# Second products that lag from inside layer one, weight sums placed one unit later, and the last unit's second products written bank by bank

**Trace summary.** The page is one execution under the profiler, slowest core; times in us unless marked ns, Lnnn a source line. Parts: engine busy times, 40 slices in busy tenths (PEclk is TensorE's granted clock), DMA queues, the critical chain, the costliest instruction groups (busy, mean ns, idle before and its releaser), DMA issues.

```text
span 1016.7 us, 11856 instructions
## 1 busy us (share of the span) xinstructions
PE 999.5 (98%) x4387; PEld 824.2 (81%) x4387; DVE 751.0 (74%) x775; ACT 733.8 (72%) x1015; POOL 170.4 (17%) x179
## 2 busy tenths in 40 slices
PE   8999999999999999999989999999999999999997
PEld 6988788888888888888868878878888887888885
DVE  4767578677777766844567788887888878878785
ACT  5766676767867777766676787778777778677763
POOL 2403143322432310001101101100110110110000
PEclk9999999999999999999999999999999999999999
DMA  7434234244244150054330011110200201100112
GB/s 201 105 70 84 53 79 108 93 110 119 109 103 109 38 150 1 1 193 153 135 140 1 1 42 22 21 43 1 42 8 35 42 0 40 30 13 1 22 21 39
DMA packets 160605, 65.45 MB, mean 64 GB/s; under 512 B 142754, under 2 KB 150052, under 8 KB 160548
## 3 DMA queue, kind: packets, MB, share of 16 engines
q1 hardware_dynamic: 152516, 48.02, 19.6%
q0 software_dynamic: 3584, 15.73, 4.1%
q10 hardware_dynamic: 4448, 0.95, 0.5%
HBM read 40.70 MB, written 23.99 MB: 64 GB/s over the span
## 4 chain that ended last, share of the span: by engine, by line
PE 92%; DVE 3%; ACT 2%; issue 1%; DMA 1%; POOL 0%; SPq 0%; DVEq 0%; ACTq 0%
PE S L1102 48%; PE U L1086 39%; PE U L1053 4%; DVE H L887 1%; DVE G L892 1%; DVE VF L848 1%; DMA extra<-in_f_logit_dram 1%; ACT G L617 1%; ACT keep L570 0%; DVE H L874 0%; DMA extra<-in_moe_w_in_dram 0%; DVE H L866 0%; PE S L1038 0%; ACT sent L627 0%; ACT extra L587 0%
## 5 line engine op out<-in xcount | busy, mean ns | idle before, releaser
L1102 PE MATMUL S<-G,W_down 128*128 128x512 f32 (+2 forms) x2304 | 568.5, 388 | 1.6 <-DVE G L892 1.4
L1102 PEld LDWEIGHTS S<-G,W_down 128*128 128x128 f32 x2304 | 432.7, 188 | 90.9 <-DVE G L892 3.3
L1086 PE MATMUL U<-VF,W_up 128*128 128x512 f32 (+1 forms) x1848 | 462.9, 390 | 5.2 <-DVE H L874 2.7
L1086 PEld LDWEIGHTS U<-VF,W_up 128*128 128x128 f32 x1848 | 345.6, 188 | 81.5 <-issue 5.1
L570 ACT ACTIVATE keep<-U 128x512 f32<-128x512 f32 (+1 forms) x352 | 208.7, 593 | 227.0 <-PE U L1086 227.0
L892 DVE TENSOR_TENSOR G<-H,G 128x1024 fp32r<-128x1024 f32 (+3 forms) x208 | 240.8, 1158 | 104.2 <-ACT G L617 103.6
L617 ACT ACTIVATE G<-H 128x1024 fp32r<-128x1024 f32 (+3 forms) x208 | 200.5, 986 | 6.3 <-DVE H L887 3.5
L887 DVE SCALAR_TENSOR_TENSOR H<-H,extra 128x1024 f32<-128x1024 f32 (+1 forms) x96 | 115.9, 1212 | 48.6 <-ACT extra L597 39.5
L874 DVE TENSOR_TENSOR H<-U,keep 128x1024 f32<-128x1024 f32 (+1 forms) x88 | 107.2, 1219 | 50.9 <-ACT keep L570 50.3
L866 DVE TENSOR_TENSOR H<-U,keep 128x1024 f32<-128x1024 f32 (+1 forms) x88 | 106.8, 1213 | 38.0 <-PE U L1086 34.6
L581 ACT ACTIVATE H<-H 128x1024 f32<-128x1024 f32 x80 | 84.4, 1055 | 0.0
(11 more groups left out here) (78 smaller groups left out, 381.5 us busy)
## 6 DMA issues: line engine op xcount, KB each, us to landing
ready_up<-G POOLq DMA_DIRECT2D x8, 896.0 KB, 3.9
W_up<-ready_up SPq DMA_DIRECT2D x8, 896.0 KB, 4.9
extra<-in_f_logit_dram SPq DMA_DIRECT2D x44, 128.0 KB, 3.2
extra<-in_x_dram SPq DMA_DIRECT2D x44, 128.0 KB, 3.3
middle<-sent SPq DMA_DIRECT2D x22, 256.0 KB, 2.7
V<-middle SPq DMA_DIRECT2D x5, 1024.0 KB, 5.2
out_dram<-extra SPq DMA_DIRECT2D x40, 128.0 KB, 2.7
ready_down<-G POOLq DMA_DIRECT2D x8, 512.0 KB, 2.9
```

The lines of the kernel that those rows point to most:

```text
L1086: mm = nc.tensor.matmul(U[:, bank, 0:w], w_form(j, wp, a), v_form(stage, vp, b), start=fresh and i == 0, stop=i == 2, skip_group_check=True)
L1102: mm = nc.tensor.matmul(S[:, 2 * d + h, 0:w], W_down[:, j, wp, at], g_of(u, e, gp)[:, h * w:(h + 1) * w], start=j == 0 and e == 0 and k == ...
```

**Timings so far.**

| | before |
|---|---|
| median of 3 runs | 1018.81 us (1016.03 to 1019.05) |
| the profiled execution's own time | 1018.87 us |
| its span, first to last instruction | 1016.7 us |
| granted clock of TensorE, mean | 0.997 |
| PE (matmuls) busy | 999.5 us, 98% |
| DVE busy | 751.0 us, 74% |
| ACT busy | 733.8 us, 72% |
| POOL busy | 170.4 us, 17% |
| matmuls | 4387 |

**Reference program.**

```python
    for t in range(S):
        h = f[:, t] * h + i[:, t] * x[:, t]       # f from a sigmoid of f_logit, i = 1 - f
...
    h = x @ w_in                                  # layer one
    g = np.maximum(0.01 * h, h)
    return (g @ w_out).astype(np.float32)
...
    h = x @ w_in                                  # layer two, beta = 1
    g = np.where(pos, h, np.where(neg, 0.0, (h + beta) ** 2 / (4.0 * beta)))
    return (g @ w_out).astype(np.float32)
```

**Change tried.** A new constant LAG = SECOND - 6 = 50 takes the place of SECOND in the order of the second products, in the slots of G and in the waits of `g_high`. Units 51 to 55 so have the lagged order too, unit 51 is the one without early, and unit 57 has one. Chunk (51, 0) is the first that uses the third slot and waits for `s_next_kept`. In layer two's loop on ScalarE the copies `take` of stage 6 stand where those of the later stages stand. Weight sums 7 stand in unit 18, no longer in 17. VectorE's three forms of unit 15 stand at its start. TensorE's loop ends with unit 103; then come `down(102, 1)` and the new `down_last(103)`, which does eight matmuls of chunk 0 (two passes for each bank), and then for each bank the third pass of chunk 0 and three passes of chunk 1. `turn` waits for two steps of `s_down` per bank there. The number of matmuls is the same.

```diff
--- before.py
+++ after.py
@@ -19,6 +19,7 @@
 PLAIN = PLAIN_STAGES * PAIRS
 SECOND = STAGES1 * PAIRS
 UNITS = STAGES * PAIRS
+LAG = SECOND - 6
 FIRST = SIZES[0]
 GROUPS = -(-FIRST // P)
 SUBS = (TOKENS - FIRST) // SUB
@@ -228,7 +229,7 @@
             n = size(u // PAIRS)
             if u < PLAIN:
                 return G[:, u % 2, part, e * SUB:e * SUB + n]
-            slot = e if u < SECOND else (2 * (u - SECOND) + e) % G_RING2
+            slot = e if u < LAG else (2 * (u - LAG) + e) % G_RING2
             return G[:, slot, part, 0:n]
 
         def by_halves(ap):
@@ -606,14 +607,16 @@
                 if u < PLAIN:
                     if u >= 2:
                         act.wait_ge(s_down, chunk_end(u - 2, 1))
-                elif u < SECOND:
+                elif u < LAG:
                     act.wait_ge(s_down, chunk_end(u - 1, e))
                 else:
-                    q = 2 * (u - SECOND) + e
+                    q = 2 * (u - LAG) + e
                     if q >= G_RING2:
-                        act.wait_ge(s_down, chunk_end(SECOND + (q - G_RING2) // 2, (q - G_RING2) % 2))
+                        act.wait_ge(s_down, chunk_end(LAG + (q - G_RING2) // 2, (q - G_RING2) % 2))
+                    elif q == 2:
+                        act.wait_ge(s_next_kept, 2 * 16 * PAIRS)
                     else:
-                        act.wait_ge(s_down, chunk_end(SECOND - 1, min(q, 1)))
+                        act.wait_ge(s_down, chunk_end(LAG - 1, q))
                 nc.scalar.activation(g_of(u, e, HI), h_of(u, e), ACT.Copy).then_inc(s_g_high, 1)
 
             def take(stage, i):
@@ -682,8 +685,8 @@
                 if j == 7:
                     single_high(ahead, 0)
                 keep_product(u, BANK_A, KEEP_U2, 4)
-                if u in (PLAIN, PLAIN + 1):
-                    weight_sums_high(6 + u - PLAIN)
+                if u in (PLAIN, PLAIN + 2):
+                    weight_sums_high(6 + (u - PLAIN) // 2)
                 if ahead < STAGES1:
                     if j in (1, 4):
                         sigmoid(sub_of(ahead, j // 4))
@@ -716,16 +719,13 @@
                     bend(u - 1)
                 if live:
                     keep_product(u, BANK_D, KEEP_M5, 3)
-                if u == SECOND + 1:
-                    take(s - 1, 2)
-                    take(s - 1, 3)
                 if SECOND < u <= UNITS:
                     g_high(u - 1, 0)
                 if u <= UNITS:
                     g_high(u - 1, 1)
                 if live:
                     keep_product(u, BANK_A, KEEP_U2, 4)
-                if u > SECOND + 1 and j == 1 and live:
+                if u > SECOND and j == 1 and live:
                     take(s - 1, 0)
                     take(s - 1, 1)
                 if live and j in (4, 5) and ahead < STAGES:
@@ -735,10 +735,7 @@
                         single_high(ahead, i)
                 if live:
                     keep_product(u, BANK_A, KEEP_U3, 7)
-                if u == SECOND:
-                    take(s - 1, 0)
-                    take(s - 1, 1)
-                if u > SECOND + 1 and j == 1 and live:
+                if u > SECOND and j == 1 and live:
                     take(s - 1, 2)
                     take(s - 1, 3)
                 if live and j == 7 and ahead < STAGES:
@@ -899,7 +896,7 @@
                     dve.wait_ge(s_taken, tiles_before(stage) + i + 1)
                     src = sent[:, 2 * d + h, 0:w]
                 else:
-                    dve.wait_ge(s_down, chunk_end(last_unit(stage), 1) - len(banks(stage)) + i + 1)
+                    dve.wait_ge(s_down, chunk_end(last_unit(stage) - 1, 1) + 2 * (i + 1))
                     src = S[:, 2 * d + h, 0:w]
                 if stage > STAGES1:
                     dve.wait_ge(s_out, 16 * STORES * (stage - STAGES1))
@@ -929,6 +926,9 @@
                     sum_early(2)
                 if u == 12:
                     scan(2, 1)
+                if u == 15:
+                    for i in (2, 3, 4):
+                        single_low(2, i)
                 g_low(u, 0)
                 if s == 0 and j + 2 < PAIRS:
                     weights_low(j + 2)
@@ -957,9 +957,6 @@
                 if u == 14:
                     for i in (0, 1):
                         single_low(2, i)
-                if u == 15:
-                    for i in (2, 3, 4):
-                        single_low(2, i)
 
             for u in range(PLAIN, SECOND):
                 s, j = u // PAIRS, u % PAIRS
@@ -974,8 +971,8 @@
                 if u > PLAIN:
                     g_low(u - 1, 1)
                 add_second_chunk(u)
-                if u in (PLAIN, PLAIN + 1):
-                    weight_sums_low(6 + u - PLAIN)
+                if u in (PLAIN, PLAIN + 2):
+                    weight_sums_low(6 + (u - PLAIN) // 2)
                 if inputs and j == 5:
                     double_low(ahead, 0)
                 if inputs and j == 6:
@@ -1118,6 +1115,31 @@
                 n = len(banks(u // PAIRS))
                 down_banks(u, e, range(n // 2, n))
 
+            def down_last(u):
+                stage, j = u // PAIRS, u % PAIRS
+                w = width(stage)
+
+                def one(i, e, k, stop=False):
+                    d, h = banks(stage)[i]
+                    wp, gp = PASSES[k]
+                    at = slice((1 - e) * DIM + d * P, (1 - e) * DIM + (d + 1) * P)
+                    return nc.tensor.matmul(S[:, 2 * d + h, 0:w], W_down[:, j, wp, at],
+                                            g_of(u, e, gp)[:, h * w:(h + 1) * w], start=False, stop=stop)
+
+                pe.wait_ge(s_g_high, chunk(u, 0))
+                for i in range(len(banks(stage))):
+                    one(i, 0, 0)
+                    one(i, 0, 1)
+                pe.wait_ge(s_g, chunk(u, 0))
+                pe.wait_ge(s_g_high, chunk(u, 1))
+                for i in range(len(banks(stage))):
+                    one(i, 0, 2).then_inc(s_down, 1)
+                    one(i, 1, 0)
+                    one(i, 1, 1)
+                    if i == 0:
+                        pe.wait_ge(s_g, chunk(u, 1))
+                    one(i, 1, 2, True).then_inc(s_down, 1)
+
             def down(u, e):
                 down_first(u, e)
                 down_second(u, e)
@@ -1148,38 +1170,35 @@
                 if u > 0:
                     down(u - 1, 1)
 
-            for u in range(PLAIN, UNITS + 2):
+            for u in range(PLAIN, UNITS):
                 stage, j = u // PAIRS, u % PAIRS
-                early, late = ((u - 1, 0), (u - 1, 1)) if u <= SECOND else ((u - 2, 1), (u - 1, 0))
-                has_early = u != SECOND + 1
-                live = u < UNITS
-                if live:
-                    if stage == PLAIN_STAGES:
-                        pe.wait_ge(s_ws, j + 1)
-                    if stage == STAGES1:
-                        pe.wait_ge(s_w2_up[j], 16)
-                    if u == PLAIN:
-                        pe.wait_ge(s_leaky, chunk(u - 1, 1))
-                    else:
-                        pe.wait_ge(s_sum, 2 * (u - PLAIN))
-                    product(u, 0)
-                    product(u, 1)
-                    product(u, 2)
+                early, late = ((u - 1, 0), (u - 1, 1)) if u <= LAG else ((u - 2, 1), (u - 1, 0))
+                has_early = u != LAG + 1
+                if stage == PLAIN_STAGES:
+                    pe.wait_ge(s_ws, j + 1)
+                if stage == STAGES1:
+                    pe.wait_ge(s_w2_up[j], 16)
+                if u == PLAIN:
+                    pe.wait_ge(s_leaky, chunk(u - 1, 1))
+                else:
+                    pe.wait_ge(s_sum, 2 * (u - PLAIN))
+                product(u, 0)
+                product(u, 1)
+                product(u, 2)
                 if has_early:
                     down_first(*early)
-                if live:
-                    pe.wait_ge(s_kept, 4 * (u - PLAIN) + 1)
-                    product(u, 3)
-                    product(u, 4)
-                    pe.wait_ge(s_kept, 4 * (u - PLAIN) + 2)
-                    product(u, 5)
+                pe.wait_ge(s_kept, 4 * (u - PLAIN) + 1)
+                product(u, 3)
+                product(u, 4)
+                pe.wait_ge(s_kept, 4 * (u - PLAIN) + 2)
+                product(u, 5)
                 if has_early:
                     down_second(*early)
-                if live:
-                    pe.wait_ge(s_kept, 4 * (u - PLAIN) + 3)
-                    product(u, 6)
-                if late[0] < UNITS:
-                    down(*late)
+                pe.wait_ge(s_kept, 4 * (u - PLAIN) + 3)
+                product(u, 6)
+                down(*late)
+            down(UNITS - 2, 1)
+            down_last(UNITS - 1)
 
 
 _INS = ["x", "f_logit", "lower_bound", "moe_w_in", "moe_w_out", "moe2_w_in", "moe2_w_out"]
```

**Effect.** Faster: a run takes 0.8% less time than it did.

| | before | after |
|---|---|---|
| median | 1017.88 us (4 runs, 1016.03 to 1019.05) | 1010.16 us (4 runs, 1009.56 to 1011.02) |
| ratio | | 0.992, 95% interval 0.9908 to 0.9932 |
| span of the profiled execution | 1016.7 us | 1007.4 us |
| PE busy | 999.5 us, 98% | 995.4 us, 99% |
| granted clock, mean | 0.997 | 0.992 |

What follows compares the result with a forecast made beforehand. TensorE, busy 98%, bounds the kernel, so only its idle and slow-clock time can be won. Gains 2.03 + 4.78 + 1.75 = 8.56 us off 1018.87 give 1010.3 us; own range 1007.5 to 1012.5, given range up to 1013.0.

Steps and rivals of the forecast that it cites:

- Unit 16: First nine matmuls of unit 16 no longer wait for VectorE's third form, moved ahead of unit 15's `g_low` pair: gain 0.31 us.
- Unit 18: Weight sums 7 one unit later let unit 18 start without waiting: gain 1.63 us, and 0.09 from the slow restart.
- The turn: Turn to the lagged order moved from unit 57 to 51: 33.28 us become 28.50, gain 4.78 us.
- GpSimd and VectorE in unit 51: `g_low(50, 1)` starts before GpSimd's stage 7 operation, so nothing charged; if both were long, unit 52 some 0.6 us later.
- Stage 8's input: Its load lands about 8 us into unit 58, where GpSimd wants it at 5.7; the 2.6 us lateness is absorbed.
- The end: Last unit's second products bank by bank: 1.1 us at PE, all stores move with the first bank; gain 1.75 us.
- The stretch in between: From unit 19 to unit 51, where the forecast gain was 0.
- The clock: Sign in the changed profile: granted clock 1.00 throughout from unit 0 on.
- unit 51's wait: Rival: unit 57's wait goes along to unit 51, PE idles over 2 us, clock drops; price 4.1 us, 1014.4, chance 0.08.
- the weight sums' wait: Rival: the wait moves to unit 18 instead of going; 2.0 us less gain, 1012.3 us, chance 0.05.
- input of stage 8: Rival: the load comes too late and PE waits at unit 64; 24 us later gives 1022.3 us, chance 0.03.

Runs made afterwards that it cites:

- forms_only: The kernel before with only VectorE's three block forms moved ahead of unit 15's `g_low`; ratio 0.9993 (0.9982 to 1.0003).
- last_only: The kernel before with only `down_last` and the new wait of `turn`, the last unit's second products going bank by bank; ratio 0.998 (0.9969 to 0.9991).

**Why the prediction was right, point by point.**

- **Unit 16** (0.31 us): failed. The cover named for it was right for the `g_low` pair, but that VectorE's forms delay no one else was wrong. They run beside GpSimd's sums, both get slower, and ScalarE and unit 16's start hang on GpSimd. forms_only puts the part at 0.0.
- **Unit 18** (1.72): right, 1.64 from unit 17 to 18 and 0.08 in the restart. The medians say 2.7 for this part. The sum was made from one execution; its wait is the middle one of the five traces, but some lose 2 us more, and the wait at unit 23 was not in it.
- **The turn** (4.78): 4.83 measured, with 0.45 us for unit 51's loss against 0.50, 10.32 us for unit 57 as the late matmuls of unit 65 had foretold, and 10.20 for 56 and 58. Of it, 1.2 us are the clock. The sum took that price as certain from one execution, but of the four traces with the whole old turn only that one shows it: against the other three the turn is worth 3.65.
- **GpSimd and VectorE in unit 51**: VectorE started first and paid nothing, as the second pair of the earlier trace rows had it, and GpSimd alone got longer (1.95 us for 1.3). The 0.6 us of both being long did not come.
- **Stage 8's input** came as late as worked out, 8.6 us into unit 58 for 8, and GpSimd waited for it; PE did not notice.
- **The end** (1.75): 1.82, and 1.8 in last_only. The 0.1 us charged for a first weight load is a term that no run shows: the 24 matmuls of `down_last` take 5.36 us where the 24 ahead of them take 5.39.
- **The stretch in between** (0): +0.76, by chance of how GpSimd's operations meet VectorE's. The first stretch of the table has luck in it too: of its 1.98 us, 0.24 were gained ahead of unit 15's last six matmuls (97.01 us for 97.25), a point that lies anywhere from 96.60 to 97.48 in the thirteen traces. That hides that the start's sum was 0.3 too high.
- **The clock** was to be 1.00 from unit 0 on. It was at every place of the change, but the record shows it down in the first 24 us, where the matmuls of both kernels are slow.
- **The rivals**: unit 51's wait is 0.15 and not 2.4 us; the weight sums' wait did not move; no input of stage 8 held PE up.

That the median comes within 0.2 us of the forecast is partly luck. The forecast took its sum of 8.56 us off the profiled execution's 1018.87, which lies 1.0 above the median of the four runs before; the medians differ by 7.7. In the profiled executions unit 16's missing 0.3 us were outweighed by chance, and the clock's 1.2 us are there in some executions only. Medians of the kernel before in the later runs were 1018.6 to 1018.8, against which the gain is 8.4 to 8.7. The four parts alone add up to 9.9 us by their ratios, but each is known to about 1 or 1.5 us only.

**What to carry to other kernels.**

Where an engine's order turns from one pattern to another, put the turn in the stage whose helper queues hold the least: the same 21 matmuls in a row cost 0.45 us in unit 51, 1.2 in unit 55, and in unit 57 3.3 with the old place of the copies to `sent` (4.6 with the slow clock) and 1.8 with the new one. Before moving an operation "into idle time", look at what runs beside it on other engines, whether both got slower where such operations met before, and who waits for those. And when stores at the end are paced by their issues, it is the first piece finished that counts, so finish pieces one by one and start the first as early as can be.

**What the runs showed that I had not expected.**

- A wait of TensorE of about 2 us has two prices. From unit 16 on it was followed by 3.4 us at half the granted clock three times (after 1.97, 2.19 and 2.38 us) and by none three times (2.38 us each); the difference is 1.2 to 1.6 us. What decides between the two is left open here.
- Five VectorE forms in one piece beside GpSimd's small sums took 0.83 us each for 0.65, and the sums 0.91 for 0.46: here both sides paid, where a single `g_low` started first paid nothing.
- The same code from unit 19 to unit 50 took 316.3 to 318.7 us in thirteen traces. All but 0.3 us of these differences lies in units 21 to 24, where GpSimd's weight preparation meets VectorE's operations; the three longest are the ones with the wait at unit 23. That is as much as most parts of this change are worth, so such parts are to be judged by their own stretch of the trace.
